# ScalarE finishes the softmax sums, the bias tables come from one table, and the first steps are reordered

### What does this kernel compute?

```python
# B, H, S, D = 2, 8, 768, 64
scores = scale * np.matmul(q, k.transpose(0, 1, 3, 2))
keep = is_global | is_local                # key < 8, or 0 <= query - key < 96
dist = np.where(is_global & ~is_local, float(n_local), np.abs(rel))
slopes = 2.0 ** (-8.0 * (np.arange(H) + 1) / H)
scores = np.where(keep, scores - slopes[:, None, None] * dist, -1e9)
a = np.exp(scores - np.max(scores, axis=-1, keepdims=True))
a = a / (np.sum(a, axis=-1, keepdims=True) + 1e-09)
x = np.matmul(a, v)                        # then [1536, 512]
h = x @ w_in                               # 512 -> 1024
solu = h * softmax(h)
x = layer_norm(solu) * g_ln @ w_out        # 1024 -> 512
h = x @ w1                                 # 512 -> 2048
out = (np.maximum(h, 0) + alpha * np.minimum(h, 0)) @ w2
```

### Which lines change?

ScalarE makes the sum plus 1e-9, with a `Copy` activation behind each step's exponentials, in place of VectorE. The table of distances holds the mask too, so that each bias table is that one table times a factor: ScalarE makes heads 0 and 1, GpSimd heads 2 to 5, VectorE heads 6 and 7, all before or beside the first steps. While the pipeline fills, VectorE takes the maxima of steps 0 and 1 before the first inverses, and of step 2 before the second; TensorE makes the scores of step 4 ahead of the transposes of step 1, and the identity transposes of that step (8) go away. The column of sums that held a constant is gone.

```diff
-    SUMS = 5
+    SUMS = 4
-    WARM_STEP = (8, 16, 8)
+    WARM_STEP = (8, 16)
+        def slope(h):
+            return 2.0 ** (-8.0 * (h + 1) / H) / SCALE
+        dist = tab[:, 2, :]
 # GpSimd
-            pool.wait_ge(bias_made, 1)
+            pool.wait_ge(bias_dve, 1)
+            for h in range(2, 6):
+                last = nc.gpsimd.tensor_scalar(bias[:, h, :], dist, -slope(h), 1.0, ALU.mult, ALU.mult)
+                if h % 2:
+                    last.then_inc(bias_pool, 1)
 # TensorE
             for m in range(STEPS):
-                scores(m)
+                if m != LAG_V:
+                    scores(m)
+                if m == LAG_V - 1:
+                    scores(m + 1)
                 if m >= LAG_V:
                     values(m - LAG_V)
-                elif m > 0:
+                elif 0 < m < LAG_V - 1:
                     keep_busy(WARM_STEP[m - 1])
                 if m >= LAG_T:
                     transposes(m - LAG_T)
 # ScalarE
+            def sums(m):
+                act.wait_ge(exp_done, 2 * m + 2)
+                wait(act, inv_ready, m)
+                nc.scalar.activation(den[:, :], rsum[:, m % 2, :], ACT.Copy, bias=1e-9).then_inc(den_ready, 1)
...
+            act.wait_ge(tab_ready, 1)
+            for h in range(2):
+                nc.scalar.activation(bias[:, h, :], dist, ACT.Copy, scale=-slope(h)).then_inc(bias_act, 1)
...
                 exps(2 * m)
                 exps(2 * m + 1)
+                sums(m)
                 if m >= LAG_T:
                     evac_p0(m - LAG_T)
 # VectorE
             def tables():
-                step(nc.vector.tensor_scalar(far[:, :], gpos, ng, -MASKED, ALU.is_ge, ALU.mult))
-                nc.vector.tensor_scalar(dist, near, nl, None, ALU.min)
-                step(nc.vector.scalar_tensor_tensor(mask, near, nl, far[:, :], ALU.is_ge, ALU.mult))
-            def bias_of(hp):
-                dist, mask = tab[:, 1, :], tab[:, 2, :]
-                for h in (2 * hp, 2 * hp + 1):
-                    slope = 2.0 ** (-8.0 * (h + 1) / H) / SCALE
-                    last = nc.vector.scalar_tensor_tensor(bias[:, h, :], dist, -slope, mask, ALU.mult, ALU.add)
-                last.then_inc(bias_made, 1)
+                step(nc.vector.tensor_scalar(far[:, :], gpos, ng, MASKED, ALU.is_ge, ALU.mult))
+                step(nc.vector.scalar_tensor_tensor(far_off, near, nl, far[:, :], ALU.is_ge, ALU.mult))
+                nc.vector.scalar_tensor_tensor(dist, near, nl, far_off, ALU.min, ALU.add).then_inc(tab_ready, 1)
+            def last_bias():
+                for h in (H - 2, H - 1):
+                    last = nc.vector.tensor_scalar(bias[:, h, :], dist, -slope(h), None, ALU.mult)
+                last.then_inc(bias_dve, 1)
...
             def inverses(m):
-                dve.wait_ge(exp_done, 2 * m + 2)
-                wait(dve, inv_ready, m)
-                nc.vector.tensor_scalar(den[:, :], rsum[:, m % 2, :], 1e-9, None, ALU.add).then_inc(den_ready, 1)
                 dve.wait_ge(den_ready, m + 1)
                 wait(dve, pn_ready, m - 1)
                 nc.vector.reciprocal(inv[:, m % 2, :], den[:, :]).then_inc(inv_ready, 1)
...
-            nc.vector.memset(rsum[:, :, SUMS - 1:SUMS], 1.0).then_inc(sums_set, 1)
...
             tables()
-            bias_of(0)
-            dve.wait_ge(sums_set, 1)
+            dve.wait_ge(tab_ready, 1)
+            last_bias()
...
-            for m in range(STEPS):
+            for m in range(2):
                 maxes(2 * m)
                 maxes(2 * m + 1)
-                if m + 1 < H // 2:
-                    bias_of(m + 1)
+            inverses(0)
+            maxes(4)
+            maxes(5)
+            inverses(1)
+            evac_p1(0)
+            inverses(2)
+            for m in range(LAG_T + 1, STEPS):
+                maxes(2 * m)
+                maxes(2 * m + 1)
                 if m >= LAG_V:
                     evac_x(m - LAG_V)
                 if m >= LAG_T:
                     evac_p1(m - LAG_T)
                 inverses(m)
```

More of the change, by code:

```diff
@@ L230, in attention_then_two_mlps @@
         zeros_ready, pt_zeros_ready = sem("zeros_ready"), sem("pt_zeros_ready")
-        tab_step, bias_made, sums_set = sem("tab_step"), sem("bias_made"), sem("sums_set")
+        tab_step = sem("tab_step")
+        tab_ready, bias_act, bias_pool, bias_dve = sem("tab_ready"), sem("bias_act"), sem("bias_pool"), sem("bias_dve")
         glob_ready = sem("glob_ready")
@@ L1007, in tables @@
             def tables():
-                near, dist, mask = (tab[:, n, :] for n in range(3))
-                r, gpos, nl, ng = rel_i[:, 0, :], rel_i[:, 1, :], lim[:, 0:1], lim[:, 1:2]
+                near, far_off, r, gpos = tab[:, 0, :], tab[:, 1, :], rel_i[:, 0, :], rel_i[:, 1, :]
+                nl, ng = lim[:, 0:1], lim[:, 1:2]
                 dve.wait_ge(iota_done, 4)
@@ L1030, in maxes @@
                 dve.wait_ge(s_done, n // 2 + 1)
-                dve.wait_ge(bias_made, min(u, H // 2 - 1) + 1)
+                if n % TILES == 0 and 0 < u < H // 2:
+                    if u < H // 2 - 1:
+                        dve.wait_ge(bias_pool, u)
+                    else:
+                        dve.wait_ge(bias_dve, 1)
                 wait(dve, exp_done, n - RING + 1)
@@ L1034, in maxes @@
                 for j in range(2):
+                    if n == 0:
+                        dve.wait_ge(bias_act, j + 1)
                     nc.vector.tensor_tensor_reduce(
```

### What does the profiler show before the change?

How to read it: one execution, slowest core, us unless ns; L and a number is a source line. 1 busy time by engine, 2 the same in 40 slices (tenths; PEclk the granted TensorE clock), 3 DMA queues, 4 the chain that set the end, 5 groups by cost and what they waited for, 6 DMA issues and landing times.

```text
span 488.8 us, 8176 instructions
## 1 busy us (share of the span) xinstructions
PE 480.9 (98%) x3128; PEld 409.8 (84%) x3128; DVE 260.1 (53%) x690; ACT 144.0 (29%) x367; POOL 182.9 (37%) x256
## 2 busy tenths in 40 slices
PE   8999999999999999999999999999999999999997
PEld 7778787888998988989888888888888888888885
DVE  7989985687756767653344334333433343334330
ACT  4878773343233242431111111121111112111111
POOL 4689996999930041030999960000000000000000
PEclk9999999999999999999999999999999999999999
DMA  7998561310000005422000000020000002000002
GB/s 190 261 229 226 157 202 49 110 64 1 1 1 0 2 0 176 168 69 104 1 0 1 1 1 0 0 87 0 1 0 1 0 1 79 9 1 1 0 1 86
DMA packets 17209, 27.89 MB, mean 57 GB/s; under 512 B 1488, under 2 KB 8208, under 8 KB 17168
## 3 DMA queue, kind: packets, MB, share of 16 engines
q1 hardware_dynamic: 16352, 26.95, 17.9%
q10 hardware_dynamic: 816, 0.39, 0.3%
HBM read 24.20 MB, written 3.15 MB: 56 GB/s over the span
## 4 chain that ended last, share of the span: by engine, by line
PE 91%; POOL 4%; DVE 2%; ACT 1%; issue 1%; DVEq 0%; POOLq 0%; ACTq 0%
PE bank L680 27%; PE bank L697 27%; PE bank L576 14%; PE bank L603 14%; PE bank L534 3%; PE bank L517 3%; PE bank L588 2%; PE bank L500 2%; POOL pr L422 2%; ACT pr L729 1%; POOL xl L383 1%; POOL wil L383 1%; DVE den L1043 0%; DVE sb L1035 0%; DVE bias L1025 0%
## 5 line engine op out<-in xcount | busy, mean ns | idle before, releaser
L1194 DVE TENSOR_SCALAR gw<-bank,acol 128x512 f32<-128x512 f32 x48 | 36.0, 750 | 143.2 <-PE bank L680 142.8
L890 ACT ACTIVATE gh<-gw 128x512 fp32r<-128x512 f32 x48 | 30.2, 632 | 209.9 <-PE bank L697 206.9
L680 PE MATMUL bank<-xh,w1h 128*128 128x512 f32 x192 | 75.0, 391 | 0.0
L680 PE MATMUL bank<-xh,w1l 128*128 128x512 f32 x192 | 74.7, 389 | 0.0
L680 PE MATMUL bank<-xl,w1h 128*128 128x512 f32 x192 | 74.7, 389 | 0.0
L697 PE MATMUL bank<-w2h,gh 128*128 128x512 f32 x192 | 74.7, 389 | 0.0
L697 PE MATMUL bank<-w2l,gh 128*128 128x512 f32 x192 | 74.7, 389 | 0.0
L697 PE MATMUL bank<-w2h,gl 128*128 128x512 f32 x192 | 74.7, 389 | 0.0
L729 ACT ACTIVATE pr<-sb,nmx 128x168 f32<-128x168 f32 x96 | 40.6, 424 | 18.4 <-DVE nmx L1035 18.4
L422 POOL TENSOR_SCALAR pr<-pr,inv 128x168 f32<-128x168 f32 x96 | 38.2, 419 | 14.2 <-DVE inv L1046 14.2
L603 PE MATMUL bank<-lnh,woh 128*128 128x384 f32 x128 | 42.9, 335 | 0.0
(11 more groups left out here) (99 smaller groups left out, 786.4 us busy)
## 6 DMA issues: line engine op xcount, KB each, us to landing
w_raw<-in_moe_w_in SPq DMA_DIRECT2D x4, 1024.0 KB, 6.1
w_raw<-in_moe_w_out SPq DMA_DIRECT2D x4, 1024.0 KB, 10.2
vw<-in_v SPq DMA_DIRECT2D x8, 384.0 KB
out<-ostg SPq DMA_DIRECT2D x12, 256.0 KB, 3.5
qT<-in_q SPq DMA_DIRECT2D x7, 384.0 KB, 4.3
kT<-in_k SPq DMA_DIRECT2D x7, 384.0 KB, 5.2
wi_raw<-in_moe_w_in SPq DMA_DIRECT2D x4, 512.0 KB, 4.9
wo_raw<-in_moe_w_out SPq DMA_DIRECT2D x4, 512.0 KB, 4.4
```

Source lines behind the costliest of these rows:

```text
L680: last = nc.tensor.matmul(gps[n % 4], w[:, q, kk, P * c:P * (c + 1)], x, start=(kk == 0 and w is w1h and x is hi), stop=(kk == KD - 1 and ...
L890: nc.scalar.activation(gh[n % GRING][:, :], gw[:, n % 2, :], ACT.Copy).then_inc(gh_ready, 1)
L1194: nc.vector.tensor_scalar(dst, src, 0.0, acol[:, f:f + 1], ALU.min, ALU.mult).then_inc(gneg_done, 1)
```

### What were the times without the change?

| | before |
|---|---|
| median of 3 runs | 490.61 us (490.23 to 490.63) |
| the profiled execution, its own time | 490.64 us |
| its span in the profile | 488.8 us |
| TensorE busy | 480.9 us (98%) |
| VectorE busy | 260.1 us (53%) |
| ScalarE busy | 144.0 us (29%) |
| GpSimd busy | 182.9 us (37%) |
| granted TensorE clock, all slices | 0.9 or more of full speed |

### Did it help?

The kernel needs nearly the same time, 0.44% less.

| | before | after |
|---|---|---|
| median of 6 runs | 490.61 us (490.23 to 490.63) | 488.40 us (488.32 to 488.68) |
| ratio, 95% interval | | 0.9956 (0.9946 to 0.9967) |
| span of the profiled execution | 488.8 us | 486.6 us |
| TensorE starts the third transposes | 19.24 us | 18.24 us |
| TensorE starts the first MLP | 71.52 us | 69.20 us |

A forecast was written before the change was run, and what follows sets the result against it. The prediction took TensorE to bound the kernel from 16.3 us on, and VectorE and ScalarE taking turns to bound the filling before. Its sum was 490.6 − 0.9 + 0.3 + 0.2 + 0.1 = 490.3 us, range 489.3 to 491.7 us.

The forecast's parts named there:

- the handover of the addition from VectorE to ScalarE: Steady attention steps: ScalarE gains 0.2 us of work, VectorE loses 0.17 us; nearly neutral, nothing in the sum.
- VectorE's slack of 0.56 us: Steady attention steps: VectorE was said to wait 0.56 us for ScalarE before its addition.
- The filling: About the first 18 us: two shortened ScalarE pauses give about 0.9 us, of which 0.4 us was kept.
- first maxima: Filling: one more dependent table operation makes VectorE reach its first maxima about 0.2 to 0.3 us later.
- 0.73 us of pause: Filling: ScalarE's pause between first and second exponentials was to shrink to the new addition, estimated at 0.2 us.
- The deduction for GpSimd: Filling: four bias tables may start GpSimd's first normalisation up to 1 us late, delaying the first transposes.
- The first MLP: At 71.52 us TensorE waits 0.35 us for GpSimd's split; gain lost there if GpSimd isn't earlier, 0.1 us off.
- The steady step: Attention behind the filling: TensorE should stay the limit at 2.77 us a step.
- The rival way to slower: Extra operation stretches the maxima-to-inverses loop past 2.77 us by 0.1 us in some 17 steps: 492.3 us; chance of slower 0.16.

### Why was the prediction wrong?

The prediction was 490.3 us, no change that counts; the kernel takes 488.4 us against 490.6, ratio 0.9956 (0.9946 to 0.9967), faster.

**Main cause, and the step that failed.** Two things gave the gain, about half each: VectorE's small addition is no longer held behind GpSimd, and the first steps are reordered. The first is the step that failed. The prediction called the handover of the addition from VectorE to ScalarE "nearly neutral", 0.17 us less on one engine and 0.2 more on another, both with slack, and put it at nothing in the sum. The 0.17 us came from one row of the filling, and so did VectorE's slack of 0.56 us before it; in the 20 steps behind, VectorE waits for ScalarE before its addition 0.22 us at most.

In the traced run of the kernel before, two of the 24 additions took 1.19 and 1.27 us, each ending 0.03 us behind a subtraction of GpSimd that had started just before. Behind the first, the late maxima, exponentials and evacuation opened a gap of 0.37 us on TensorE. Behind the second TensorE had a gap of 0.44 us, and GpSimd, given the inverses later, stayed in the chain of waits until the first MLP. Four runs show what this costs:

- Moving the addition alone to ScalarE, in the kernel before, took the median from 490.18 to 489.39 us and the span from 488.8 to 487.5 without making the filling faster.
- Putting it back alone in the changed kernel cost 1.2 us (489.57 against 488.40), with additions held for 1.24 and 1.23 us again.
- Leaving it on VectorE as a `tensor_reduce`, in the kernel before, removed both holds, all 24 at 0.15 to 0.17 us, though it met the same subtraction at the same moment; the kernel took 489.67 us. This shows that the hold belongs to this kind of instruction. That GpSimd's operation is what holds it rests on the ends, 0.03 us apart in all four long additions; no run moved the subtraction.
- Putting back the old order of the first steps alone in the changed kernel cost 1.2 us too (489.61 against 488.40).

The Trainium skill gives a reason in "SBUF — State Buffer", section "Who interferes with whom": VectorE's `tensor_scalar`, when it runs in a mode that uses two ports, and GpSimd contend for one pair of ports, the first to start keeps it for its whole instruction, and `tensor_reduce` on this chip never contends. The traces agree: 1.19 us held against 0.15 us for the reduction; and an addition that started 0.01 us ahead of the subtraction (26.57 and 26.58 us) took 0.16 us. For that mode the Trainium skill, in "VectorE: DVE Perf Modes", section "Mode 2×_2P — use both read ports for one tensor", asks for an even outermost count, or an odd one that is equal in source and destination. The additions meet that with five columns (before) and with four (the addition put back), and both were held; no row of a trace names the mode.

**The filling, mis-sized.** The prediction kept 0.4 us of 0.9. TensorE's third transposes came 1.00 us earlier. Two of its steps held: first maxima 0.2 to 0.3 us later (8.43 to 8.66), and 0.73 us of pause replaced by about 0.2. The deduction for GpSimd was wrong: its four bias tables took 1.78 us in all and were done at 9.5 us, well before the first inverse, and its first normalisation became shorter, 1.55 us for 2.13. With the old order put back in the changed kernel the third transposes started at 19.48 us, so the order is worth 1.24 us there; the tables cost 0.17 us and ScalarE's addition 0.07, where the prediction took off 0.5.

**The first MLP, wrong in sign.** The prediction took 0.1 us off because GpSimd would not come earlier. It did: its last split for the first MLP ends at 67.73 + 1.28 = 69.01 us, where it was 70.10 + 1.27 = 71.37, and the wait of 0.35 us vanished. The holds alone don't explain that wait: with the reduction in place of the addition, in the kernel before, no hold was left, and TensorE still waited 0.32 us. It was gone in each kernel that had the addition on ScalarE.

**The steady step, right.** TensorE's step stayed at 2.77 us, and the added 0.2 us on ScalarE fitted into its pauses. The rival way to slower, a loop stretched by 0.1 us a step, didn't happen; its 492.3 us lay outside the prediction's own range of 489.3 to 491.7 us.

**The sum, from the two traces.** How much earlier TensorE starts each thing: 1.00 us in the filling, less 0.09 in the steps up to the eighth transposes; 0.43 and 0.50 at the two late transposes; 0.07 in the steps behind; 0.41 at the first MLP. That is 2.32 us, of which 2.2 show in the span. The last three terms, 0.98 us, belong together, since the chain from the second hold to the first MLP goes through GpSimd.

Still open: how the order's gain divides between VectorE's maxima ahead and TensorE's scores ahead wasn't tried, nor why VectorE pauses for 0.45 us in the kernel with the reduction. The 2.2 us are taken against five runs at 490.6 us and one at 490.23; against the 490.18 us of its later runs the gain is 1.8 us. That one hold fewer in some runs makes the difference of these levels would fit in size (0.43 or 0.50 us); it is argued, not shown.

### What carries over to other kernels?

Look at the longest of a small repeated operation, not only its median: the `tensor_scalar` here took 0.17 us in the median, and 1.2 us where it landed behind the start of a GpSimd operation of 1.28 us. Follow the chain of waits from such an instruction: the price can fall due on another engine, much later. Before a small VectorE operation is judged harmless beside a busy GpSimd, try it on ScalarE or in another form, as the `tensor_reduce` here. And when an operation is moved between engines, count the meetings that go away as well as the time of the work.

### What did the runs show of the hardware?

- The hold is for the rest of one GpSimd instruction: in the kernel before seven more additions, beside GpSimd's normalisations of 0.41 us, took 0.24 to 0.38 us, and behind the start of its subtractions they took 1.19 and 1.27 us. It depends on who starts first: additions that started 0.01 and 0.10 us ahead of a subtraction took 0.16 and 0.17 us.
- VectorE's reciprocal of the same four or five columns is not held: 0.17 and 0.18 us inside subtractions of 1.28 us.
- It works the other way too: GpSimd's first normalisation, four operations, took 2.13 us, beside VectorE's `scalar_tensor_tensor` bias tables, which read two tables in SBUF, and 1.55 us when they were gone. One of its operations took 0.99 us in the kernel before, where the median is 0.41. In "SBUF — State Buffer", section "Who interferes with whom", the Trainium skill says that a VectorE instruction with two SBUF inputs contends with a GpSimd instruction that reads SBUF; these rows agree, though the tables alone weren't isolated from the other table work.
- GpSimd made four bias tables of 128x336 in 1.78 us, and VectorE two in 0.58 us.
